# Turning the tokens of blocks 1 to 8 with VectorE and a trip through memory

## The diff under test

For blocks 1 to 8 the 128 x 512 sum of a tile is no longer transposed by TensorE. VectorE transposes each 32 x 32 block of it where it stands (`transpose`) into one of two buffers; the sync engine stores that buffer to memory, waits until it has landed, and loads it back in four transfers that put the blocks in their places in `raw`, whose layout changes. ScalarE's copies out of PSUM for these tiles go away; the first ScalarE and VectorE steps that read `raw` wait for the loads. Block 0 is still turned by TensorE. Besides, in `first_steps` alone, the order of the steps in a tick changes: the values step comes right after the scores, ahead of the normalisation and the split.

```diff
               (attention, "exp", k), (attention, "normalise", k), (v, "v", at), (attention, "turn", k - 1)]
+    if attention and v:
+        stages = [stages[n] for n in (1, 3, 4, 2, 0, 5, 6, 7)]
     return [(stage, t) for wanted, stage, t in stages if wanted and 0 <= t < T]
...
         at("r1", "lr", t)
-        at("r3", "turn_u", t)
         at("b", "lr", t + 1)
-        at("c", "turn_u", t + 1)
     z = Z_BLOCKS.get(b)
...
     if nxt is not None:
-        if s < 2:
-            t = 4 * nxt + 2 * s
-            extra[2].append(("turn_u", t))
-            extra[3].append(("turn_u", t + 1))
-        elif s == 2:
+        if s == 2:
             extra[0].append(("item", (nxt, B11)))
             extra[2].append(("item", (nxt, T2)))
-        else:
+        elif s == 3:
             extra[2] += [("item", (nxt, T3)), ("item", (nxt, B22)), ("item", (nxt, B21))]
...
             t = 4 * nxt + 2 * s
-            early.append(("lr", t))
-            before.append(("lr", t + 1))
+            early += [("lr", t), ("turn_u", t)]
+            before += [("lr", t + 1), ("turn_u", t + 1)]
         elif s == 2:
...
         assert place["u_items"] + 16 * NW <= place["vg_h"] and end["u_items"] <= place["ws_h"]
-        raw = put("raw", [P, KC, 2 * NW], F32, place["ws_h"])
+        raw = put("raw", [P, 4, 4, KC, HB], F32, place["ws_h"])
         partial = put("partial", [P, 4, DM], F32, place["ws_h"])
...
+        def quarter(c, j):
+            return raw[:, 2 * j:2 * j + 2, :, 2 * c:2 * c + 2].rearrange("p j r c i -> p c (j r) i")
+        def by_32(a):
+            return a.rearrange("p c (x i) -> p c x i", i=HB)
         def source(e):
-            return {B11: raw[:, 0:2, 0:NW], B21: raw[:, 2:4, 0:NW], B22: raw[:, 2:4, NW:2 * NW], T3: raw[:, 0:2, NW:2 * NW],
-                    T1: t1_sb[:], T2: t2_sb[:], T4: t2_sb[:]}[e]
+            return {B11: quarter(0, 0), B21: quarter(1, 0), B22: quarter(1, 1), T3: quarter(0, 1),
+                    T1: by_32(t1_sb[:]), T2: by_32(t2_sb[:]), T4: by_32(t2_sb[:])}[e]
...
                 if b:
-                    sp.wait_ge(turned, 4 * (b - 1) + j + 1)
+                    if b == 1:
+                        sp.wait_ge(turned, j + 1)
+                    else:
+                        sp.wait_ge(u_blocked, 4 * (b - 2) + j + 1)
                     sp.wait_ge(u_stored[j], 16 * b)
                 sp.dma_start(u_d[4 * b + j], xu[:, j]).then_inc(u_stored[j], 16)
+            def spill_u(b, j):
+                t = 4 * b + j
+                sp.wait_ge(u_blocked, t - 3)
+                if t >= 6:
+                    sp.wait_ge(u_moved[(t - 2) % 4], 64 * ((t - 2) // 4))
+                sp.dma_start(blocks_d[j % 2], u_blocks[j % 2][:].rearrange("p b c i -> p b (c i)")).then_inc(u_spilled[j % 2], 16)
+            def gather_u(b, j):
+                sp.wait_ge(u_spilled[j % 2], 16 * (2 * (b - 1) + j // 2 + 1))
+                if j == 0:
+                    sp.wait_ge(item_lo, ITEMS * b)
+                for c in range(4):
+                    src = blocks_d[j % 2].rearrange("(r k) b x -> k r b x", r=4)[:, :, c]
+                    sp.dma_start(raw[c * HB:(c + 1) * HB, j].rearrange("p r c i -> p r (c i)"), src).then_inc(u_moved[j], 16)
...
                 if nxt is not None and s < 2:
+                    spill_u(nxt, 2 * s)
                     store_u(nxt, 2 * s)
+                    gather_u(nxt, 2 * s)
                 if z and s == 1:
                     if s < 2:
+                        spill_u(nxt, 2 * s + 1)
                         store_u(nxt, 2 * s + 1)
+                        gather_u(nxt, 2 * s + 1)
                         if nxt + 1 < NB:
...
                 if n == 0:
-                    pool.wait_ge(turned, NT)
+                    pool.wait_ge(u_blocked, NT - 4)
                     pool.wait_ge(u_stored[j], 16 * NB)
...
                 act.wait_ge(turned, t + 1)
-                if t >= 4:
-                    act.wait_ge(item_lo, ITEMS * (t // 4))
-                nc.scalar.copy(raw[:, :, t % 4 * P:(t % 4 + 1) * P],
-                               ps[:, 6].rearrange("p (c n) -> p c n", c=KC)).then_inc(turned_out, 1)
+                nc.scalar.copy(raw[:, t].rearrange("p r c i -> p c r i"),
+                               ps[:, 6].rearrange("p (c r i) -> p c r i", c=KC, r=4)).then_inc(turned_out, 1)
                     if e == B11:
-                        act.wait_ge(turned_out, 4 * b + 4)
+                        if b == 0:
+                            act.wait_ge(turned_out, 4)
+                        else:
+                            for n in range(4):
+                                act.wait_ge(u_moved[n], 64 * b)
                     if b >= 2:
...
                     act.wait_ge(combined, 4 * b + [T1, T2, T3, T4].index(e) + 1)
-                nc.scalar.copy(item(b, e)[:, 0], source(e)).then_inc(item_hi, 1)
+                nc.scalar.copy(by_32(item(b, e)[:, 0]), source(e)).then_inc(item_hi, 1)
...
+            def turn_u(t):
+                dve.wait_ge(u_ready, t + 1)
+                if t == 4:
+                    for n in range(3):
+                        dve.wait_ge(y_last_stored[n], 16 * T // 3)
+                if t >= 6:
+                    dve.wait_ge(u_spilled[t % 2], 16 * ((t - 4) // 2))
+                nc.vector.transpose(u_blocks[t % 2][:].rearrange("p b c i -> p c b i"),
+                                    xu[:, t % 4].rearrange("p (c b k) -> p c b k", c=KC, b=4)).then_inc(u_blocked, 1)
             def combine(b, n):
-                dve.wait_ge(turned_out, 4 * b + 4)
+                if b == 0:
+                    dve.wait_ge(turned_out, 4)
+                else:
+                    for j in range(4):
+                        dve.wait_ge(u_moved[j], 64 * b)
                 if n == 0:
                         dve.wait_ge(item_lo, ITEMS * b)
-                    nc.vector.tensor_tensor(t1_sb[:], raw[:, 0:2, NW:2 * NW], raw[:, 0:2, 0:NW], ALU.subtract).then_inc(combined, 1)
+                    nc.vector.tensor_tensor(by_32(t1_sb[:]), quarter(0, 1), quarter(0, 0), ALU.subtract).then_inc(combined, 1)
                 elif n == 1:
                     dve.wait_ge(combined, 4 * b + 1)
-                    nc.vector.tensor_tensor(t2_sb[:], raw[:, 2:4, NW:2 * NW], t1_sb[:], ALU.subtract).then_inc(combined, 1)
+                    nc.vector.tensor_tensor(by_32(t2_sb[:]), quarter(1, 1), by_32(t1_sb[:]), ALU.subtract).then_inc(combined, 1)
                 elif n == 2:
-                    nc.vector.tensor_tensor(raw[:, 0:2, NW:2 * NW], raw[:, 2:4, NW:2 * NW], raw[:, 0:2, NW:2 * NW],
-                                            ALU.subtract).then_inc(combined, 1)
+                    nc.vector.tensor_tensor(quarter(0, 1), quarter(1, 1), quarter(0, 1), ALU.subtract).then_inc(combined, 1)
                 else:
                     dve.wait_ge(item_lo, ITEMS * b + T2 + 1)
-                    nc.vector.tensor_tensor(t2_sb[:], raw[:, 2:4, 0:NW], t2_sb[:], ALU.subtract).then_inc(combined, 1)
+                    nc.vector.tensor_tensor(by_32(t2_sb[:]), quarter(1, 0), by_32(t2_sb[:]), ALU.subtract).then_inc(combined, 1)
                 dve.wait_ge(item_hi, ITEMS * b + e + 1)
-                nc.vector.tensor_tensor(item(b, e)[:, 1], source(e), item(b, e)[:, 0], ALU.subtract).then_inc(item_lo, 1)
+                nc.vector.tensor_tensor(by_32(item(b, e)[:, 1]), source(e), by_32(item(b, e)[:, 0]), ALU.subtract).then_inc(item_lo, 1)
...
                     bank = 6
-                    pe.wait_ge(turned_out, n)
+                    if n == 4:
+                        pe.wait_ge(turned_out, 4)
+                    else:
+                        pe.wait_ge(u_ready, n)
                 else:
```

More of the change, by code:

```diff
@@ L413, in program @@
         o_sb = put("o_sb", [P, 4, DM], F32, end["prods"])
-        assert end["o_sb"] <= end["y_sb"]
+        u_blocks = [put("u_blocks0", [P, 4, KC, HB], F32, end["o_sb"]), put("u_blocks1", [P, 4, KC, HB], F32, place["blocks"])]
+        assert end["u_blocks0"] <= end["y_sb"]
         zx_h = put("zx_h", [P, 3, DM], F32R, place["qk_in"])
@@ L440, in program @@
         u_d = nc.dram_tensor("u_d", (NT, P, DM), F32, kind="Internal").ap()
+        blocks_d = nc.dram_tensor("blocks_d", (2, P, 4, KC * HB), F32, kind="Internal").ap()
         part_d = nc.dram_tensor("part_d", (NT, P, DM), F32, kind="Internal").ap()
@@ L472, in program @@
             c1_added c1_rounded c1_ready c2_rounded c2_ready
-            lr_done u_ready turned turned_out combined item_hi item_lo
+            lr_done u_ready u_blocked turned turned_out combined item_hi item_lo
             round_done evicted uu_done cc_done c21_done h11_done hcc_done h21_done l11_done lcc_done l21_done
@@ L484, in program @@
         u_landed = [sem(f"u_landed{n}") for n in range(4)]
+        u_moved = [sem(f"u_moved{n}") for n in range(4)]
+        u_spilled = [sem(f"u_spilled{n}") for n in range(2)]
         u_stored = [sem(f"u_stored{n}") for n in range(4)]
@@ L498, in program @@
```

(4 more changed lines are left out.)

## The program it belongs to

```python
# 1: attention inside chunks of 64 tokens, 8 heads of 64
scores = q_c @ k_c.T / sqrt(64); attn = softmax(scores); x = attn @ v_c
# 2: gated layer
u, v = split(relu(x @ w_in)); v_n = layer_norm(v)
x = (u * (w_spatial @ v_n + b_spatial)) @ w_out
# 3: low-rank mix over tokens, then a feed-forward layer of width 2048
u = x + (x.T @ U @ V).T
out = u + relu(u @ w_ch1) @ w_ch2
```

## Where the time went without the edit

| | |
|---|---|
| time, median of 3 runs | 1306.21 us (1306.13 to 1307.22) |
| the profiled execution: its time, its span | 1307.23 us, 1305.6 us |
| TensorE matmul busy | 1282.5 us (98%) |
| VectorE busy | 711.3 us (54%) |
| ScalarE busy | 598.7 us (46%) |
| GpSimd busy | 253.4 us (19%) |
| TensorE busy between 700 and 900 us | 200.00 us |
| TensorE busy between 30 and 60 us; VectorE there | 28.26 us; 26.11 us |
| memory traffic | 185.11 MB, 142 GB/s in the mean |
| TensorE share of the chain of waits that ended last | 84% |

### Profiler output for the unedited kernel

The page is one execution under the profiler, slowest core; times in us unless marked ns, Lnnn a source line. Parts: engine busy times, 40 slices in busy tenths (PEclk is TensorE's granted clock), DMA queues, the critical chain, the costliest instruction groups (busy, mean ns, idle before and its releaser), DMA issues.

```text
span 1305.6 us, 25094 instructions
## 1 busy us (share of the span) xinstructions
PE 1282.5 (98%) x9684; PEld 1149.0 (88%) x9684; DVE 711.3 (54%) x1240; ACT 598.7 (46%) x1255; POOL 253.4 (19%) x333
## 2 busy tenths in 40 slices
PE   6999999999999999999999999999999999999998
PEld 5899789889978987888898899999989999989987
DVE  6858547844864557845646544444734444334434
ACT  4545535634563346545555544445533333333332
POOL 5403111210311255300000000005910011101110
PEclk9999999999999999999999999999999999999999
DMA  9233403421340457436445425336732554245521
GB/s 315 72 98 87 142 1 90 127 76 41 88 128 1 122 168 275 154 130 217 172 139 209 159 106 194 154 124 223 258 111 106 205 210 155 100 165 210 204 88 48
DMA packets 107964, 185.11 MB, mean 142 GB/s; under 512 B 46864, under 2 KB 55184, under 8 KB 107600
## 3 DMA queue, kind: packets, MB, share of 16 engines
q1 hardware_dynamic: 97056, 148.19, 33.6%
q0 software_dynamic: 10800, 35.40, 7.4%
HBM read 112.77 MB, written 70.78 MB: 141 GB/s over the span
## 4 chain that ended last, share of the span: by engine, by line
PE 84%; DVE 7%; ACT 4%; issue 3%; DMA 1%; POOL 1%; SPq 0%; DVEq 0%; ACTq 0%
PE ps L1253 18%; PE ps L1254 17%; PE ps L1255 17%; PE ps L1437 9%; PE ps L1436 9%; PE ps L1435 9%; PE ps L1426 1%; DMA qk_in<-in_qkv 1%; DVE vg_l L1119 1%; DVE p_sb L1060 1%; ACT pt_sb L823 1%; DVE ssum L1054 1%; PE ps L1270 1%; DVE ssum L1056 1%; PE ps L1297 1%
## 5 line engine op out<-in xcount | busy, mean ns | idle before, releaser
L1435 PE MATMUL ps<-u_items,c1w 128*128 128x256 f32 x848 | 240.4, 284 | 1.2 <-POOL c1w L749 1.2
L1437 PE MATMUL ps<-u_items,c1w 128*128 128x256 f32 x848 | 240.4, 284 | 0.0
L1436 PE MATMUL ps<-u_items,c1w 128*128 128x256 f32 x848 | 240.3, 283 | 0.0
L1253 PE MATMUL ps<-c,hid 128*128 128x512 f32 x576 | 228.9, 397 | 0.0
L1254 PE MATMUL ps<-c,hid 128*128 128x512 f32 x576 | 227.3, 395 | 0.0
L1255 PE MATMUL ps<-c,hid 128*128 128x512 f32 x576 | 224.5, 390 | 0.0
L1188 DVE TENSOR_TENSOR prods<-prods 128x512 f32<-128x512 f32 x72 | 51.7, 719 | 267.5 <-ACT prods L993 267.5
L1435 PEld LDWEIGHTS ps<-u_items,c1w 128*128 128x128 f32 x848 | 162.2, 191 | 11.8 <-POOL c1w L749 1.6
L1436 PEld LDWEIGHTS ps<-u_items,c1w 128*128 128x128 f32 x848 | 162.2, 191 | 9.2
L1437 PEld LDWEIGHTS ps<-u_items,c1w 128*128 128x128 f32 x848 | 162.2, 191 | 0.0
L1255 PEld LDWEIGHTS ps<-c,hid 128*128 128x128 f32 x576 | 108.3, 188 | 24.9
(11 more groups left out here) (148 smaller groups left out, 2822.8 us busy)
## 6 DMA issues: line engine op xcount, KB each, us to landing
items_d<-u_items SPq DMA_DIRECT2D x63, 512.0 KB, 3.4
u_items<-items_d SPq DMA_DIRECT2D x43, 512.0 KB, 8.8
qk_in<-in_qkv SPq DMA_DIRECT2D x36, 512.0 KB, 3.9
late_items<-items_d SPq DMA_DIRECT2D x20, 512.0 KB, 12.3
zx_raw<-x SPq DMA_DIRECT2D x36, 256.0 KB, 3.1
xu<-x SPq DMA_DIRECT2D x36, 256.0 KB, 3.0
u_d<-xu SPq DMA_DIRECT2D x36, 256.0 KB, 3.0
part_d<-o_sb POOLq DMA_DIRECT2D x36, 256.0 KB, 2.8
```

Of the source, the lines that this page charges most:

```text
L1253: nc.tensor.matmul(outs, lh, rh, start=first, stop=False)
L1435: nc.tensor.matmul(o, hi, u[:, 0, c], start=first and c == 0, stop=False, skip_group_check=True)
L1436: nc.tensor.matmul(o, hi, u[:, 1, c], start=False, stop=False, skip_group_check=True)
L1437: last = nc.tensor.matmul(o, lo, u[:, 0, c], start=False, stop=stop and c == 1, skip_group_check=True)
```

## On the chip

Run time went up by 2.1%.

The changed kernel takes 1334.64 us, median of 6 runs (1332.51 to 1335.92), against 1306.38 us for the kernel before (1305.53 to 1307.22) on the same chip: ratio 1.0214, 95% interval 1.0201 to 1.0228. It is 28 us slower; 1297 us was forecast, with a range up to 1320.

The account below looks back on a forecast made before the run. The second stage was taken as bound by TensorE: 1306.2 - 14.4 (turns) - 2 (opening) + 7 (queue stalls) = 1296.8 us. Predicted 1297 us, between 1287 and 1320; faster 0.6, same 0.08, slower 0.32.

Parts of the forecast that it names:

- The turns cost TensorE 0.45 us each, 14.4 us in all.: Second stage: taking 32 token-tile transposes out of TensorE's stream was to save 0.45 us each, 14.4 us.
- The opening gives 2 us back.: Opening: values step ahead of norm and split, to recover 2 us of TensorE's 4.8 us wait for VectorE.
- VectorE's transposes cost nothing.: Second stage: 32 block transposes, about 1 us each, counted as nothing because VectorE is busy about half the time.
- The queue stalls cost 7 us.: Prepared blocks: store landings and loads on the sync queue delay ScalarE's slot 2 eviction; 7 us charged for all stalls.
- strongest form: Sync queue slower by 1 us a tile, holding TensorE some 4 us in 8 blocks: 32 us, about 1322 us; slower overall 0.32.
- weak form: Sync queue stalls: most blocks just pass, those also loading low-rank tiles start the queue later; 7 us in all.
- should just pass: Most blocks: four tiles landed after 25 to 29 us, TensorE needing ScalarE's slot 2 eviction about 28 us in.
- The granted clock was not in the sum.: TensorE in the second stage: the forecast sum has no term for a change of its clock.

## Afterwards

### Why the prediction was wrong

The main cause of the loss is that the new path through memory is too long for the place where its result is read. With TensorE's turns the tokens of a block were in `raw` 23.1 us after the block's start (in the block that started at 549.4 us, at 572.5 us), with the trip through memory 29.6 us after it (555.5 to 585.1 us). ScalarE must have them ahead of its eviction in slot 2, so TensorE waits for that eviction in every block, 28.8 us in all, and in four of the eight blocks its clock falls behind the waits, about 11 us more. That is 40 us against the 17 us that the change saves.

*The turns cost TensorE 0.45 us each, 14.4 us in all.* Right. Undisturbed slots with two turns went from 12.13 to 11.24 and from 11.91 to 11.01 us, 0.89 to 0.90 us for two.

*The opening gives 2 us back.* Right. The first round starts 2.5 us earlier, and the new order alone made the kernel before 2.1 us faster.

*VectorE's transposes cost nothing.* Right in the sum. The estimate of 1 us each had no row behind it; they take 0.71 us. With all 32 transposes kept and only the readers of the loads moved to the next slot, the kernel took 1301.3 us, less than before. With the two stores of a slot issued ahead of their loads, the five blocks without low-rank tiles were 1.6 to 1.8 us shorter than before, of the 1.78 us that the turns give. The Trainium skill, "VectorE: DVE Perf Modes", section "The three transpose paths", says that VectorE transposes only within 32x32 blocks. The trace agrees: the 32 tiles needed 128 loads, four each, to put their blocks in place. The transpose is the cheap part of the new path.

*The queue stalls cost 7 us.* This is the step that failed, and the failure is one of size: the stalls measured 28.8 us. The mechanism was named, with its strongest form (4 us in each of 8 blocks, 32 us and 1322 us), and the weak form was taken for the likely one. Three numbers went wrong together. The landing of a store was taken as 2.5 us, from one wait of a quiet stretch; here it is 3.45, 3.37, 3.60 and 2.35 us in one block, with other stores and loads under way, and the median from issue to landing is 3.2 us (2.1 to 4.9). The forecast put the landing of the last tile at 25 to 29 us into a block and TensorE's need at 28 us, and called that "should just pass"; but the landing came at 29.6 us, and two ScalarE operations lie between landing and round, the first read of `raw` (item B11) and the eviction itself, which need about 1.2 us (TensorE starts at 586.4, the loads landed at 585.1). And a block with low-rank tiles starts its first store later than the forecast allowed (block 2: 9.8 us in, at 611.7, against 5.9 us in block 1). In blocks 2 and 4 that is because the queue, which goes in order, stands 3.8 us ahead of a load for the low-rank product until TensorE has freed its buffer; TensorE's waits there were 4.9 and 6.7 us. Block 0, which loads such tiles too and whose first store goes out 9.5 us in, waits longest, 7.0 us. With the two stores of a slot ahead of their loads the waits fell from 28.8 to 9.8 us, all of it in blocks 0, 2 and 4, and the time to 1305.5 us.

The Trainium skill, "DMA: Bandwidth & Descriptors", section "Anatomy of one DMA", gives a transfer about 2.0 us of fixed cost, most of it the confirmation of the last write, and a part that grows with the bytes; for 256 KB its formula, fitted to GpSimd's path, makes about 2.6 us, an estimate. The median of 3.2 us here, on the sync queue and beside other traffic, is above it.

*The granted clock was not in the sum.* The forecast put it at nothing without a reason, and it is what carries the time past even the strong form of the stalls. It stood at 1.00 between 700 and 900 us of the kernel before, where TensorE had no gaps. Behind the waits of 2.9, 4.9 and 6.7 us it is 0.50, 1.2 GHz, for 5.3 to 5.6 us, and matmuls with 256 columns follow after 0.21 in place of 0.12 us; blocks 2, 3 and 4 lose 2.8 to 2.9 us each beyond the wait, and block 0 some 2 us. The four blocks with waits of 0.6 to 2.4 us lose 0.2 to 0.3 us. The Trainium skill, "TensorE: Matmul & The Clock Gate", section "What's actually happening", says that an idle TensorE is set to half its rate. The trace agrees with 0.50 behind those three waits.

The sum with the measured sizes, in the spans: 1305.6 - 14.2 - 2.5 + 28.8 + 1.4 + 11.6 = 1330.7 us, the span of the profiled execution; the 11.6 us is the remainder and not measured by itself; half of the added time at the slow pace, 9.7 us, is the larger part of it. What stays open is how much the changed kernel would win if the loads of the low-rank tiles went by another queue: with the readers one slot later it still lost 7.5 us to waits for them, against 0.2 us before.

### What to carry to other kernels

Work that moves from a bound engine to a trip through memory has a length as well as a price: add up the chain (sum, transpose, store landed, loads issued, loads landed, the reader, the operation that the reader holds back) and compare it with the slot in which the reader stands; a result within its error is not a pass. Several stores and loads that follow each other tile by tile on one in-order queue pay every landing in full, so issue the stores of all tiles that are ready first, and move the reader behind the evictions that the bound engine waits for. Look too for a transfer in that queue that waits for a buffer: it holds back all behind it. A stall of the bound engine is to be counted with the clock that it may lose.

### What the runs showed of the hardware

A 128x512 fp32 transpose in 32x32 blocks takes VectorE 0.71 us (32 of them, 711 to 714 ns). A load of 64 KB in 512-byte pieces occupies the sync queue 0.43 us (median of 128), no less than a store of 256 KB with 0.38 us (median of 32), and lands after 2.0 us, where the store takes 3.2 us (medians). What these loads cost the queue is their issue, 1.75 us for the four of a tile in most cases. Behind a wait of 4.86 us TensorE ran at a granted clock of 0.50 for 5.5 us. Behind the waits of 2.0 to 2.4 us in blocks 1, 5 and 6 the clock stayed at 1.00, yet behind one of 2.27 us in block 0 matmuls went at half pace for 3.2 us: the length of one wait did not tell.
